# VectorE's order at the hand-over to the experts: the last two token tiles' positions ahead of the third quarter's weight remainder, third and fourth quarters in one run

### What does this kernel compute?

```python
def reference(...):
    x = attention(q, k, v, proj)             # 1536 tokens x 512
    x = gate(x @ w_in) @ w_out               # 512 -> 2048 -> 512
    noisy_logits = x @ w_gate + log1p(exp(x @ w_noise)) * noise
    top2 = argpartition(-noisy_logits, 2, axis=1)[:, :2]
    top2_w = softmax over the two chosen logits
    for e in range(8):                       # w1[e] 512 x 1024, w2[e] 1024 x 512
        for k in range(2):
            mask = top2[:, k] == e
            h = maximum(x[mask] @ w1[e], 0.0)
            out[mask] += top2_w[mask, k, None] * (h @ w2[e])
    return out
```

### What does the change do?

VectorE's program between the routing of the last two token tiles and block 0 takes its steps in another order. Before: remainder of quarter 2, positions of the last two tiles, remainder of quarter 3. After: positions, remainder of quarter 2, remainder of quarter 3. No operation is added, removed or resized, and the semaphore `s_w2_ready` is still raised by the last remainder.

```diff
             b_xlo(0)
             choose(NPH - 1)
             one_hots(NPH - 1)
-            rests(2)
             positions(NPH - 1)
-            rests(3).then_inc(s_w2_ready, 1)
+            rests(2, 3).then_inc(s_w2_ready, 1)
             blk(0)
             dve.memset(sums[:], 0.0)
             dve.wait_ge(s_counted, 1)
```

### Where does the old version spend its time?

One profiled execution on the slowest core, in us unless ns is written; L12 is line 12 of the kernel. 1 busy time (PEld: TensorE's weight loads), 2 busy tenths in 40 slices (PEclk: granted clock), 3 DMA queues, 4 the chain that ended last, 5 costly groups with the idle time before them and its releaser, 6 DMA issues.

```text
span 936.1 us, 13028 instructions
## 1 busy us (share of the span) xinstructions
PE 892.4 (95%) x4156; PEld 705.2 (75%) x4157; DVE 372.5 (40%) x655; ACT 341.7 (37%) x515; POOL 353.5 (38%) x260
## 2 busy tenths in 40 slices
PE   8999999999999999999999999999999999999960
PEld 6666777677667888888888877888888888888850
DVE  5566777777622223223322437322211222222234
ACT  3455555665443334434443342222222222222210
POOL 2113333310105742223422344530612656665555
PEclk9899999999999999999999999999999999999995
DMA  4236454522108799990100075842915799896558
GB/s 95 65 84 156 113 146 110 136 60 52 44 24 259 238 348 348 348 299 23 68 1 1 24 265 195 295 155 80 357 45 209 239 311 353 253 326 238 205 164 279
DMA packets 161169, 164.10 MB, mean 175 GB/s; under 512 B 47876, under 2 KB 117092, under 8 KB 161128
## 3 DMA queue, kind: packets, MB, share of 16 engines
q1 hardware_dynamic: 132856, 96.27, 33.8%
q0 software_dynamic: 19424, 52.43, 17.8%
q10 hardware_dynamic: 8848, 14.88, 4.7%
HBM read 108.35 MB, written 51.95 MB: 171 GB/s over the span
## 4 chain that ended last, share of the span: by engine, by line
PE 89%; DVE 3%; POOL 3%; issue 2%; ACT 1%; DMA 1%; POOLq 0%; ACTq 0%; DVEq 0%
PE ps_scores L1580 15%; PE ps_po L1604 15%; PE ps_po L1389 13%; PE ps_scores L1377 7%; PE ps_scores L1449 4%; PE ps_ab L1440 4%; PE ps_ab L1438 4%; PE ps_ab L1439 4%; PE ps_scores L1451 4%; PE ps_scores L1450 4%; PE ps_scores L1361 4%; PE ps_scores L1589 3%; PE ps_ab L1344 2%; PE ps_ab L1335 1%; POOL y_low L785 1%
## 5 line engine op out<-in xcount | busy, mean ns | idle before, releaser
L635 POOL TENSOR_TENSOR w_lo<-w_raw,w_hi 128x2048 fp32r<-128x2048 f32 (+1 forms) x44 | 166.7, 3789 | 153.6 <-DMA w_hi<-in_moe_w_dram 46.4
L1389 PE MATMUL ps_po<-probs,v_sums 128*128 128x258 f32 (+1 forms) x384 | 141.2, 491 | 1.6 <-ACT o_sums L845 1.6
L690 POOL TENSOR_TENSOR h_gate<-h_quad,h_over 128x512 f32<-128x512 f32 x48 | 61.7, 1286 | 155.3 <-ACT h_quad L874 155.0
L1036 DVE TENSOR_REDUCE row_max<-ps_scores 128x1 f32<-128x768 f32 x96 | 91.5, 956 | 66.5 <-PE ps_scores L1361 65.9
L1389 PEld LDWEIGHTS ps_po<-probs,v_sums 128*128 128x128 f32 x384 | 67.4, 191 | 60.1 <-issue 54.9
L1204 DVE TENSOR_SCALAR h_relu<-ps_scores 128x512 f32<-128x512 f32 x27 | 18.7, 691 | 224.9 <-PE ps_scores L1580 224.8
L833 ACT ACTIVATE probs<-ps_scores 128x768 f32<-128x768 f32 x96 | 77.7, 810 | 81.5 <-PE ps_scores L1377 81.5
L669 POOL TENSOR_TENSOR X_T<-o_sums,row_rinv 64x512 f32<-64x512 f32 (+1 forms) x32 | 34.2, 1087 | 149.6 <-DMA row_rinv<-rr_dram 149.5
L1604 PE MATMUL ps_po<-w_hi,h_T_hi 128*128 (+1 forms) x216 | 87.1, 403 | 0.0
L1580 PE MATMUL ps_scores<-w_hi,x_T_hi 128*128 (+1 forms) x216 | 84.9, 393 | 0.6 <-DVE x_T_lo L1199 0.6
L1580 PE MATMUL ps_scores<-w_hi,x_T_lo 128*128 (+1 forms) x216 | 84.7, 392 | 0.0
(11 more groups left out here) (214 smaller groups left out, 1527.8 us busy)
## 6 DMA issues: line engine op xcount, KB each, us to landing
w_raw<-in_moe_w_dram SPq DMA_DIRECT2D x32, 1024.0 KB, 7.4
w_hi<-in_moe_w_dram POOLq DMA_DIRECT2D x30, 1024.0 KB, 7.6
rows_dram<-zero_row SPq DMA_DIRECT2D x1, 26624.0 KB, 81.4
done_dram<-zero_row SPq DMA_DIRECT2D x1, 7936.0 KB, 104.0
x_rows<-rows_dram ACTq DMA_DIRECT2D x29, 256.0 KB, 5.4
done_dram<-y_rows ACTq DMA_DIRECT2D x27, 256.0 KB, 4.1
w_hi<-in_moe_w_in_dram POOLq DMA_DIRECT2D x8, 512.0 KB, 4.6
w_raw<-in_moe_w_in_dram SPq DMA_DIRECT2D x8, 512.0 KB, 3.9
```

Of the source, the lines that this page charges most:

```text
L635: return pool.tensor_tensor(w_lo[:, slot, bass.ds(at, n)], w_raw[:, slot, bass.ds(at, n)], w_hi[:, slot, bass.ds(at, n)].bitcast(F32), ALU ...
L1036: dve.reduce_max(mx[:, h % 2, t:t + 1], s_bank(s), AX_X).then_inc(s_max_made, 1)
L1389: ins = pe.matmul(ps_po[:, at:end], VS[:, n % 2, c, :], Pf[:, g % 3, at:end], start=(c == 0), stop=(c == QT - 1))
```

### How long did it take before?

| what | value |
|---|---|
| time, median of 3 runs | 938.16 us (935.99 to 938.9) |
| the profiled execution's own time | 937.73 us |
| its span in the trace | 936.1 us |
| mean granted TensorE clock, share of full speed | 0.978 |
| PE busy | 892.4 us (95%) |
| PEld (weight loads) busy | 705.2 us (75%) |
| DVE busy | 372.5 us (40%) |
| ACT busy | 341.7 us (37%) |
| POOL busy | 353.5 us (38%) |
| chain that ended last, share by engine | PE 89%, DVE 3%, POOL 3%, issue 2%, ACT 1%, DMA 1% |

### What was expected?

The prediction took VectorE's chain through its tables to block 1's relu, on which TensorE waits, as the bound. 2.29 us added less 0.2 us given back made 2.1: 938.16 + 2.1 = 940.3 us, within 938.3 to 942.0.

### Did it help?

New time over old: 1.0021, so close to no change.

| | before | after |
|---|---|---|
| median of 20 runs | 936.75 us | 938.47 us |
| lowest, highest | 935.0, 938.9 us | 934.97, 941.81 us |
| span of the profiled execution | 936.1 us | 936.8 us |
| mean granted clock | 0.978 | 0.979 |

The changed kernel takes 1.0021 times as long, with a 95% interval of 1.0011 to 1.0031. On 936.75 us that is 2.0 us (1.0 to 2.9); the two medians alone differ by 1.72 us. The three runs known ahead of the prediction had a median of 938.16 us; over twenty runs the kernel before stands at 936.75 us, so the difference counts and not the absolute time. The forecast was 940.3 us, 2.1 us more than 938.16.

A forecast was written before the change was run, and what follows sets the result against it.

The forecast's parts named there:

- the positions gain nothing by being first: VectorE before block 0: positions still end near 573.67 us, waiting for TensorE's last ranks (572.73 us); the scatter starts no earlier.
- 2.29 us added, 0.2 us given back, 2.1 us left: VectorE ahead of block 0's relu: remainder adds 2.29 us, shorter wait for ScalarE returns 0.2; block 1's relu 2.1 later.
- nothing gives the delay back: TensorE behind block 0: busy without a gap and the weights shift with it, so the 2.1 us stay to the end.
- the remainder was free before: VectorE before the last positions: quarter 2's 2.29 us from 570.51 us ran while TensorE still made ranks, until 572.73 us.
- the clock falls in TensorE's new wait: TensorE in block 0: some 2.2 us idle could halve its clock, costing about 1.2 us more, 941.5 us; slower had 0.31.

### Why was the prediction right, and what it did not see?

**The outcome.** The prediction said 2.1 us more, within 0.3%, and put slower by more than 0.3% at 0.31. Measured over 20 runs of each kernel: 938.47 against 936.75 us, ratio 1.0021 (1.0011 to 1.0031), 1.0 to 2.9 us more. The main cause is the one that was named. VectorE reaches the last token tiles' positions before TensorE has made the ranks that they need. A remainder of 2.29 us that VectorE used to make in that time now stands behind the positions, and delays the relu of block 0, the signal for w2 and the routing tables, for which TensorE waits. The shown number: with that remainder left out (ScalarE copies the raw weights in its place, so the result is not the kernel's) the changed order took 936.61 us, ratio 0.9999 (0.9989 to 1.0009) to the kernel before. So behind the positions the remainder costs 2 us, and in its old place no more than the noise of some 1 us. With both remainders ahead of the positions the time was 937.10 us, ratio 1.0003 (0.9994 to 1.0013): where they stand decides.

How near 2.1 comes to 2.0 us is in part luck. The profiles of the two kernels give 1.7 us, and others, with TensorE's clock otherwise, 0.8 and 2.45 us, as told below. The absolute 940.3 us stood on a median of three runs, 938.16 us, which lies 1.4 us above that of twenty; the measured 938.47 us is 0.17 us from the lower end of the range of 938.3 to 942.0 us.

**Step: the positions gain nothing by being first.** Right. VectorE waits 2.12 us for the ranks in the profile after. The scatter that follows the positions starts no earlier relative to the ranks (1.66 us behind their start in both profiles), and it decides nothing: with both remainders ahead of the positions their last step began 4.76 instead of 1.22 us behind the start of the ranks, and the time was the 937.10 us given above.

**Step: 2.29 us added, 0.2 us given back, 2.1 us left.** The mechanism was right, the size a little large in the profiles of the two kernels. There the relu of block 0 starts 2.03 us later relative to the start of the ranks (5.71 against 3.68 us), not 2.29: the two remainders run back to back in 4.49 us and not in twice 2.29, and the relu had started 0.09 us behind the last remainder's end and now starts 0.08 us ahead of it. The 0.2 us given back behind it are right: the second low half of block 0 on VectorE starts 1.82 us later (7.76 against 5.94 us). TensorE's product of block 0 with w2 starts 2.01 us later (6.86 against 4.85 us). But block 1's product with w2 starts only 1.70 us later. The forecast said that TensorE shifts with VectorE and that nothing gives the delay back; it left out the wait of 0.28 us that TensorE had before ahead of block 1's second hidden half. It is gone after, as TensorE is itself late by then and finds the relu of block 1 done. The chain of waits after the change therefore runs over the relu of block 0 and then TensorE, no longer through the tables.

**Step: the remainder was free before.** This is the step that failed as a general statement: it held for the profile at hand and was mis-sized for others. In that profile TensorE's granted clock was 0.51 from 568 to 571 us (1.2 GHz for nearly all of it), which made block 0's first half take 4.17 us and the ranks late. The changed kernel's profile was alike, at 0.67 from 565 to 568 us and 0.76 in the next 3 us, and 4.29 us. In the profiles of six other runs it was 1.00 there and that half took 2.9 us; three of the six had fifteen transposes, whose result nobody reads, in TensorE's waits ahead of it. With them the old order hid only 0.83 us of the 2.29. With seventeen more in the new wait the change cost 0.79 us (22.16 against 21.37 us from block 0's first product to block 1's product with w2).

That remainder was then not free in its old place either. In the profile in which it was left out, with the clock at 1.00, the same stretch took 20.78 us, 0.59 us less than the 21.37 us, although VectorE stood 0.78 us waiting for ScalarE's copy. The times are too coarse to show those 0.59 us.

| granted clock in this stretch, from block 0's first product to block 1's product with w2 | old order | changed order | cost of the change |
|---|---|---|---|
| down in block 0's first half, up behind it | 21.73 us | 23.55 us | 1.82 us |
| 1.00 throughout (the first waits filled; in the changed order the new one too) | 21.37 us | 22.16 us | 0.79 us |
| 1.00 in the first half; in the changed order it fell behind the new wait | 21.37 us | 23.82 us | 2.45 us |

Each figure is from one profile.

The Trainium skill says, on the page "TensorE: Matmul & The Clock Gate", section "Part 1: The HAM clock gate", that a gate halves TensorE's clock according to how busy the engine has been of late. The traces here agree on the two levels (0.51 and 1.00 over 3 us), and filled waits were followed by a clock of 1.00 in all three profiles that had them. Open waits ahead of block 0 were followed by it too in three of five, so that filling did it is not shown.

**The risk that was named: the clock falls in TensorE's new wait.** It was priced at 1.2 us and given as the way to a result beyond 0.3%. One profile shows it. With the first waits filled and the new one, of 1.97 us, left open, the granted clock went to 0.87 and then 0.56, and block 0's product with w2 took 6.81 instead of 5.45 us, 1.36 us more. With seventeen transposes in that wait it took 5.48 us at a clock of 1.00. But the changed kernel's own profile, with a wait of 1.96 us, kept its clock, so one profile says neither that it falls nor that it doesn't. The median stayed within 0.3%. The highest single time after, 941.81 us against 938.9 us before, had the lowest mean granted clock of the twenty, 0.974; but it lies 3.3 us above the median, more than one such fall costs, and no trace of such a time was taken.

**Rivals that fell.** The wait for the relu alone is not the cause: with the relu put between the remainders, TensorE waited 1.54 us for w2's remainder instead, and the kernel took 938.13 us, ratio 1.0018 (1.0007 to 1.0029). Nor is it the scatter that follows the positions, as above.

**What stays open.** How often the clock falls in each of these places. The measured 2.0 us is an average over such executions, and the intervals of about 0.1% on each side don't separate a cost of 0.8 from one of 1.8 us in the totals: in the changed order with all these waits filled the time was 1.0008 (0.9997 to 1.0019) of the kernel before, with the new wait left open 1.0011 (0.9999 to 1.0024), and the old order with its first waits filled 0.9993 (0.9981 to 1.0004). The first and the last of these lie 0.0015 or 1.4 us apart, where the traces say 0.79. The totals also carry what happens elsewhere: a different clock between 10 and 20 us (0.83 or 1.00) moved this whole part of the execution by some 1.4 us, and from block 1's product with w2 to the end the eight profiles took 345.6 to 347.1 us. So the difference in cost rests on traces, one for each case. Whether still more VectorE work behind the positions would cost its full length was not measured.

### What carries over to other kernels?

Work placed in an engine's wait for another engine is free up to the length of that wait; before moving such work behind the wait, look at what ends it and by when, because moving the waiting step forward gains nothing. Read the granted clock of the stretch in which that length was measured: here, with the positions first, VectorE's wait was 2.1 us in the profile with TensorE's clock down and 0.5 to 1.1 us in four with it up, so one pair of profiles gave the cost of this change as 1.8 us and another as 0.8 us. A wait of some 2 us made on TensorE can cost more than its length: behind one of two such waits the clock fell, and the next product took 1.36 us more. And look at the clock of all that comes before: two profiles of the same code stood 1.66 us apart by the time they reached the changed part.

### What did the runs show of the hardware that was not expected?

The clock's fall is not repeatable from the waits alone. Ahead of block 0 TensorE stood idle for 1.29 and 0.60 us in the kernel before and for 1.31 and 0.60 us with the remainder taken off VectorE, and was busy for 1.43 of the 3 us in both; the next 3 us were granted 0.51 in one and 1.00 in the other. Behind waits of 1.96 and 1.97 us in block 0 the next 3 us were granted 1.00 and 0.56.

GpSimd's issue of a scatter stretches beside VectorE's remainder. Its timeline after the change, then the first line of the same scatter before:

```profile
572.28 2.77 POOL L698 DMA_INDIRECT rows_dram<-X,pos  x1 [4.04 <-DVE pos L1147]
575.35 1.90 POOL L698 DMA_INDIRECT rows_dram<-X,pos  x1 [0.30 <-issue]
577.55 0.97 POOL L698 DMA_INDIRECT rows_dram<-X,pos  x1 [0.31 <-issue]
578.83 0.97 POOL L698 DMA_INDIRECT rows_dram<-X,pos  x1 [0.30 <-issue]
```

```profile
573.94 2.77 POOL L698 DMA_INDIRECT rows_dram<-X,pos  x1 [4.26 <-DVE pos L1147]
```

After the change the first two overlap the 4.49 us of remainders and take 2.77 and 1.90 us, the others 0.97 us; before, the first alone is stretched. With both remainders ahead of the positions all four took 0.97 us. The issue that starts beside a remainder ends 0.84 us behind that remainder's end: before at 576.71 against 575.87 us, after at 577.25 against 576.41 us. The Trainium skill, page "SBUF — State Buffer", section "SBUF: two separate sides", describes a port pair that VectorE and GpSimd share under an exclusive lock: between a VectorE operation with two SBUF inputs, as the remainder is, and a GpSimd operation that reads SBUF, the one that starts first keeps it until it ends. These durations agree with that; that the issue reads SBUF is not shown by a run. It cost nothing measurable here: no part of this scatter stands on the chain that ended last between block 0 and block 1, and the rows of block 2 are loaded only after the routing tables.
